# Attention, experts and feed-forward on one core: the place of VectorE's value sums, and of two weight loads

**Trace summary.** How to read it: one execution, slowest core, us unless ns; L and a number is a source line. 1 busy time by engine, 2 the same in 40 slices (tenths; PEclk the granted TensorE clock), 3 DMA queues, 4 the chain that set the end, 5 groups by cost and what they waited for, 6 DMA issues and landing times.

```text
span 1936.9 us, 35634 instructions
## 1 busy us (share of the span) xinstructions
PE 1898.7 (98%) x13140; PEld 1729.4 (89%) x13141; DVE 996.2 (51%) x1920; ACT 818.5 (42%) x1719; POOL 522.6 (27%) x507
## 2 busy tenths in 40 slices
PE   8999899999999999999999999999999999999999
PEld 8988788898999999999989988999999999999998
DVE  5888733313223131321313167666677777776665
ACT  5988613423223232322323254444444444444444
POOL 2255442212211111221112332222222222222222
PEclk8999899999999999999999999999999999999999
DMA  9988524413213131321314121001110000100000
GB/s 196 230 179 176 131 70 140 144 43 120 76 43 130 43 130 43 118 66 54 130 43 140 66 87 33 32 32 36 57 37 32 32 32 32 32 32 32 32 33 22
DMA packets 94361, 152.24 MB, mean 79 GB/s; under 512 B 18912, under 2 KB 62048, under 8 KB 91488
## 3 DMA queue, kind: packets, MB, share of 16 engines
q1 hardware_dynamic: 70304, 100.24, 16.9%
q0 software_dynamic: 24000, 51.26, 9.7%
HBM read 110.54 MB, written 40.40 MB: 78 GB/s over the span
## 4 chain that ended last, share of the span: by engine, by line
PE 88%; DMA 4%; DVE 3%; issue 2%; POOL 1%; ACT 1%; another core or an unknown queue 0%; DVEq 0%; SPq 0%; POOLq 0%; ACTq 0%
PE banks L854 14%; PE banks L853 14%; PE banks L852 14%; PE banks L843 13%; PE banks L845 13%; PE banks L844 13%; PE banks L833 3%; DMA slot_row<-row_w,slot_w 2%; PE banks L734 1%; PE banks L711 1%; POOL slot_row L540 1%; PE banks L720 0%; DVE w_lo L1413 0%; PE banks L773 0%; DMA v_raw<-in_v 0%
## 5 line engine op out<-in xcount | busy, mean ns | idle before, releaser
L843 PE MATMUL banks<-x_hi,w_hi 128*128 128x256 f32 x2304 | 637.8, 277 | 3.5 <-DVE g L1562 1.7
L845 PE MATMUL banks<-x_hi,w_lo 128*128 128x256 f32 x2304 | 637.2, 277 | 2.0 <-issue 2.0
L844 PE MATMUL banks<-x_lo,w_hi 128*128 128x256 f32 x2304 | 637.1, 277 | 1.3 <-issue 1.3
L852 PE MATMUL banks<-w_hi,h_hi 128*128 128x512 f32 x1184 | 467.9, 395 | 3.0 <-DVE h_lo L1515 3.0
L854 PE MATMUL banks<-w_hi,h_lo 128*128 128x512 f32 x1184 | 466.2, 394 | 0.2 <-issue 0.2
L853 PE MATMUL banks<-w_lo,h_hi 128*128 128x512 f32 x1184 | 463.4, 391 | 0.0
L843 PEld LDWEIGHTS banks<-x_hi,w_hi 128*128 128x128 f32 x2304 | 433.1, 188 | 7.5 <-issue 2.3
L844 PEld LDWEIGHTS banks<-x_lo,w_hi 128*128 128x128 f32 x2304 | 433.2, 188 | 4.1 <-issue 1.6
L845 PEld LDWEIGHTS banks<-x_hi,w_lo 128*128 128x128 f32 x2304 | 433.4, 188 | 1.7 <-issue 1.7
L674 POOL TENSOR_SCALAR large<-u_sq 128x512 uint8<-128x512 f32 x144 | 223.3, 1551 | 567.5 <-ACT u_sq L1165 301.8
L1439 DVE SCALAR_TENSOR_TENSOR h_lo<-banks,h_hi 128x512 fp32r<-128x512 f32 x144 | 99.6, 692 | 369.6 <-ACT h_hi L1095 203.4
(11 more groups left out here) (169 smaller groups left out, 2070.7 us busy)
## 6 DMA issues: line engine op xcount, KB each, us to landing
w_raw<-in_moe_w SPq DMA_DIRECT2D x32, 1024.0 KB
y<-y_rows SPq DMA_DIRECT2D x17, 1024.0 KB
q_sb<-in_q SPq DMA_DIRECT2D x32, 288.0 KB
x_rows<-x_sb SPq DMA_DIRECT2D x32, 288.0 KB
out_x<-y_sb SPq DMA_DIRECT2D x36, 256.0 KB, 2.1
k_raw<-in_k SPq DMA_DIRECT2D x16, 288.0 KB
v_raw<-in_v SPq DMA_DIRECT2D x16, 288.0 KB
w_raw<-in_moe_w_in SPq DMA_DIRECT2D x4, 1024.0 KB
```

The source lines that it names most:

```text
L843: pe.matmul(part, hi, x_hi[:, c, :], start=(c == 0), stop=False)
L844: pe.matmul(part, hi, x_lo[:, c, :], start=False, stop=False)
L845: mm = pe.matmul(part, lo, x_hi[:, c, :], start=False, stop=(c == NC - 1))
L852: pe.matmul(p_y[m][:, :], hi, w_hi[par][:, o:o + DM], start=(j == 0), stop=False)
```

**Starting point.**

- time, median of 3 runs: 1932.35 us (1929.09 to 1934.95)
- the profiled execution's own time: 1938.64 us
- its span: 1936.9 us
- PE busy: 1898.7 us (98%)
- DVE busy: 996.2 us (51%)
- ACT busy: 818.5 us (42%)
- POOL busy: 522.6 us (27%)
- PE's share of the chain that ended last: 88%

**Task.**

```python
k_p = k.reshape(B, H, Sp, pool, D).mean(axis=3)      # B 8, H 8, S 576, D 64, pool 8
v_p = v.reshape(B, H, Sp, pool, D).mean(axis=3)
attn = softmax(scale * q @ k_p.T)                    # per batch and head
x = (attn @ v_p) as (4608, 512)
noisy = x @ w_gate + log1p(exp(x @ w_noise)) * noise
top2, top2_w = the two largest of noisy, their softmax
out[mask] += top2_w * (relu(x[mask] @ w1[e]) @ w2[e])  # 8 experts, 512 -> 1024 -> 512
h = out @ w_in                                       # 512 -> 2048
return (h - tanh(h)) @ w_out
```

**Patch.** In every batch but the last, the next batch's first part of values is added at step 5 and no longer at step 4. For batch 0 its own first part of values is added right behind its first keys, ahead of the steps, and the second part at step 2 and no longer at step 3; `add_late` is told its place in the new order. Of the spare matmuls on TensorE (`keep_clock`) those at step 3 of batch 0 go. In the last batch, weight piece 2 is loaded ahead of the routing stores and of the store of the batch before's last two heads, piece 3 behind them.

```diff
                 if not is_first(b):
                     store_x(b - 1, 2)
+                if is_last(b):
+                    sp.wait_ge(split_lo, 4)
+                    load_w(2, w_src(0, 2))
                 if not is_last(b):
                     load_v(b + 1, 1)
                     load_q(b + 1, 1)
...
                 if is_last(b):
-                    for c in range(2, NCH):
-                        sp.wait_ge(split_lo, 4 * (c - 1))
-                        load_w(c, w_src(0, c))
+                    sp.wait_ge(split_lo, 8)
+                    load_w(3, w_src(0, 3))
...
-                    if first and s < 4:
+                    if first and s < 3:
                         keep_clock(4)
...
-            def add_late(raw, part, i, landed_in):
+            def add_late(raw, part, i, landed_in, nth):
...
-                dve.wait_ge(late_added, i + 1)
+                dve.wait_ge(late_added, nth)
...
-                    add_late(k_raw, part, part, k_in[part])
+                    add_late(k_raw, part, part, k_in[part], 2 * part + 1)
...
-                    add_late(v_raw, part, 2 + part, v_in[part])
+                    add_late(v_raw, part, 2 + part, v_in[part], 2 * part + 2)
...
             pool_keys(0, 0)
+            pool_values(0, 0)
...
-                    if s == 2 and first:
-                        pool_values(b, 0)
-                    if s == (3 if first else 1):
+                    if s == (2 if first else 1):
                         pool_values(b, 1)
...
                     if s == 4 and not last:
                         pool_keys(b + 1, 0)
+                    if s == 5 and not last:
                         pool_values(b + 1, 0)
```

**Predicted.** TensorE was taken as almost always busy in the first 236 us, so only waits reaching it count. 1.8 + 3.5 + 2.7 + 2 = 10 us, less 2 us, gave 1924 us, range 1917 to 1932 us.

**Outcome.** The edit hardly moved the run time (-0.18%).

| | before | after |
|---|---|---|
| time, median of 20 runs | 1932.41 us | 1927.82 us (1922.49 to 1931.75) |
| ratio, 95% interval | | 0.9982 (0.9974 to 0.999) |
| the profiled execution's own time | 1938.64 us | 1931.75 us |
| its span | 1936.9 us | 1930.1 us |
| PE busy | 1898.7 us | 1891.4 us |

Both profiled executions lie high among the runs of their kernel, so the 6.8 us between their spans are not the size of the effect.

The account below looks back on a forecast made before the run.

Parts of the forecast that it names:

- I had counted 3.5 us: Batch 3, next values added at step 5: VectorE's 3.02 us load wait and TensorE's 3.57 us idle go; 3.5 us returned.
- The risk I named: Value sums at step 5 delay routing, six batches lose about 1 us each; with a lower starting clock 1939 us; slower 0.08.
- The step that failed: From 246 us on the kernel is expert and feed-forward matmuls, which the change does not touch.
- 2.7 us of idle time: Last batch: third weight piece issued six microseconds sooner, ending ScalarE's 3.33 us wait and TensorE's 2.73 us idle; returns 2.7 us.
- 2 us of clock: Granted clock of 0.73 in the 16 us behind the last batch's stall costs about 4 us; 2 us counted as returned.
- First batch, counted as 1.8 us: Four spare matmuls ahead of batch 0's fourth scores, 1.97 us in line on TensorE, go; 1.8 us returned.
- The 2 us taken off: Taken from the 10 us sum: VectorE near its limit in the middle batches, GpSimd scatters may hold the next loads.

**Why the prediction was wrong.**

**The forecast was 1924 us, 8.4 us faster; measured were 4.6 us between the medians, and 3.5 us by the ratio of 0.9982.** The direction was right and the size about twice too large. The three parts of the change, each alone, brought 3.5 us (values at step 5), 1.0 us (first batch) and 0.5 us (weight loads) between medians; only the first is clear of the noise.

**Main cause of what was measured: the value sums at step 5.** With that part alone the kernel took 1927.59 us, ratio 0.9982, the same ratio as the whole change. I had counted 3.5 us, from one wait of 3.02 us for the value load in batch 3 and the 3.57 us that TensorE idled behind it; alone it brought 1931.1 - 1927.59 = 3.5 us. That the two numbers agree is partly luck. The mechanism was right, shorter waits for the values, but as far as ten traces tell the place was mostly another. In batch 3 TensorE still idled 2.91, 0.49 and 2.13 us in the three traces with the values at step 5, against 2.31 to 3.85 us in the seven with them at step 4. From batch 1 to batch 7 the three took 141.4 us on average and the seven 144.6 us; of these 3.2 us batch 3 gave 0.3 (its stretch took 14.3, 16.0 and 20.5 us in the three, so this share is the least certain), and some 1.6 us came between the value preparation at step 5 and that at step 1 of the next batch in batches 5 and 6, for which I had counted nothing. In batch 6 VectorE waited 0.69 to 2.48 us for the values in the seven traces and at most 0.52 us in the three. The risk I named, that the sums at step 5 would push the routing behind them and cost each batch about 1 us, did not show in these averages.

**The step that failed: that from 246 us on the change touches nothing, so that TensorE's gain in the last batch (2.7 us of idle time and 2 us of clock) goes to the end.** The gain itself was there, and larger: the 2.7 us were read from one trace, and four other executions with the old order idled 4.14 to 5.25 us in one stretch at that place. From the matmuls of step 1 of the last batch that prepare the values for the routing (its first gate) to the transpose of the second block's gathered rows TensorE took 51.7 us on average in five traces with the old order of the two weight loads (52.19, 51.41, 51.15, 52.34, 51.60) and 45.9 us in five with the new one (45.88, 45.42, 46.57, 45.24, 46.50): 5.8 us. But the early loads alone gave 1930.57 us, ratio 0.9998 (0.9988 to 1.0008). The third block starts with the transpose of its gathered token rows (its turn), and GpSimd issues that gather behind all its scatters of token slots, one after another; GpSimd did not become faster. In the trace of the early loads alone TensorE waited 7.19 us there, and 8.86 us with the whole change; the clock then was at its lower level, the turn took 1.97 us instead of 1.03. By the fourth block's turn the lead was gone: from the last batch's first gate TensorE took 101.3 us to it with the early loads alone, and 101.9 and 100.6 us in the traces of the other two parts alone, which have the old order. I had asked what TensorE waits for before, and not what it would come to wait for once it was ahead.

**What the wait is made of, as the runs showed.** Two things held the gather. One was 2 MB of the second expert's weights, loaded just when GpSimd waits for its own store: with these loads behind the gather, the kernel after took 1921.65 us in place of 1927.82, and the kernel before 1927.99 us in place of 1932.93, so they cost some 5 us whether weight pieces 2 and 3 of the last batch are loaded early or late. The other is the train of scatters, and it is what swallows the gain of the early pieces: with the 2 MB out of the way the kernel before took 1927.99 us with the pieces late and 1927.25 us with them early; with four scatters also moved into an idle stretch of GpSimd, 1927.42 and 1923.54 us, each of these sizes known to about 2 us. How far the train is behind differs: in the kernel after with only the 2 MB moved, its last scatter was issued 60.94 us after the last batch's first gate and TensorE waited 0.38 us; in the trace of the whole change it was issued 63.76 us after it. These 2.8 us and the 4.6 us by which GpSimd waited longer for its store (8.17 against 3.54 us) make up most of the wait of 8.86 us.

**First batch, counted as 1.8 us.** No gain is shown: alone the part gave 1930.09 us, ratio 0.9997 (0.9985 to 1.0008), which does not exclude 1.8 us. The traces show why less comes back than the 1.97 us that the spare matmuls took. They had filled time at the lower clock; without them the needed work behind them runs at it, and from the fourth scores to the first gate TensorE took 2.99 us in place of 1.87, with a granted clock of 0.53 in place of 0.83 between 22.3 and 24 us. The matmuls that end batch 0's value preparation at step 5 began at 31.77 us with this part alone, and at 31.92 us in a trace with the old first batch whose clock also came back early. The trace before had them at 36.20 us, but its granted clock was still 0.50 from 24 to 30 us, as in one other of the seven traces with the old first batch.

**The 2 us taken off** were for VectorE, near its limit in the middle batches, and for scatters on GpSimd that might hold the next loads. The scatters did hold something, but it was the gather behind attention and not the value loads.

**What to carry to other kernels.**

When a stage gets faster, list what the next stage waits for on the other engines and how much later than now each could come; the gain ends at the first of these that does not move. A queue that works in order (here GpSimd's scatters) shows as harmless as long as it starts each job when its input comes; if it starts them late, as here by several us, a faster producer need not buy anything. Price a term that hangs on the clock or on a load's landing from more than one execution: here one trace put the gain of a part into the wrong batch.

**What the runs showed of the hardware that was not expected.**

- One store of GpSimd held it for 8.17 us when 2 MB of other loads were issued 0.07 us later, and for 3.54 us without them.
- The clock level at the same code differed between executions: the stretch from 98 to 124 us had 1.00 in the trace with the values at step 5 alone and 0.80 in the trace of the whole change, where TensorE had idled 2.91 us in it against 0.49 us. With the whole change and the 2 MB loads moved, which has the same code there, it was 1.00 after 2.13 us of idle time. The third turn ran at the lower level (1.2 GHz) after waits of 4.45, 7.19 and 8.86 us, and at the upper (2.4 GHz) after 0.38, 2.76 and 3.10 us; after the 3.10 us the clock fell about 1 us behind the turn's start.
- Between 269.5 and 276.7 us of the trace before, TensorE had gaps of up to 1.03 us between single matmuls that nothing in the profile releases. Nine other traces don't have them; the cause stays open.
- One of six executions of the kernel after with the 2 MB moved took 2687.85 us, at a mean granted clock of 0.654; the other five took 1917.0 to 1924.54 us at 0.994 or more. The cause stays open.
